# Block-causal attention with scores in both layouts and 65-column values, TensorE's tiles of a kind in one run

**Profiler page.** How to read it: one execution, slowest core, us unless ns; L and a number is a source line. 1 busy time by engine, 2 the same in 40 slices (tenths; PEclk the granted TensorE clock), 3 DMA queues, 4 the chain that set the end, 5 groups by cost and what they waited for, 6 DMA issues and landing times.

```text
span 1221.6 us, 19616 instructions
## 1 busy us (share of the span) xinstructions
PE 1206.6 (99%) x6612; PEld 1040.6 (85%) x6612; DVE 444.5 (36%) x1047; ACT 498.7 (41%) x1150; POOL 696.5 (57%) x629
## 2 busy tenths in 40 slices
PE   6999999999999999999999999999999999999998
PEld 5888888887768999999999999779998999999997
DVE  5777777774435223232323221233212112121211
ACT  3454445453114433443443443344344444444432
POOL 3337657472725666565666656435665665665664
PEclk9999999999999999999999999999999999999999
DMA  5336353631101000000000013200000000000000
GB/s 167 115 113 155 122 152 105 153 114 36 48 1 43 1 1 1 1 1 1 0 0 0 0 52 131 93 1 1 27 1 1 26 1 26 0 26 0 26 1 27
DMA packets 34637, 54.08 MB, mean 44 GB/s; under 512 B 3991, under 2 KB 13209, under 8 KB 34585
## 3 DMA queue, kind: packets, MB, share of 16 engines
q1 hardware_dynamic: 34296, 51.92, 14.3%
q10 hardware_dynamic: 288, 1.48, 0.3%
HBM read 43.95 MB, written 4.72 MB: 40 GB/s over the span
## 4 chain that ended last, share of the span: by engine, by line
PE 99%; SPq 0%; DMA 0%; DVE 0%; POOL 0%; issue 0%; POOLq 0%
PE scores_ps L405 33%; PE bank L419 33%; PE bank L293 13%; PE bank L278 5%; PE scores_ps L254 4%; PE scores_ps L1029 4%; PE bank L1048 2%; PE scores_ps L434 1%; PE scores_ps L246 1%; PE bank L543 1%; PE scores_ps L543 1%; PE bank L1051 1%; PE scores_ps L257 0%; PE bank L1017 0%; PE bank L529 0%; DMA k_raw<-kT 0%
## 5 line engine op out<-in xcount | busy, mean ns | idle before, releaser
L459 POOL TENSOR_TENSOR w_lo<-w_raw,w_hi 128x512 fp32r<-128x512 f32 x192 | 249.2, 1298 | 265.9 <-ACT w_hi L455 265.9
L490 DVE SCALAR_TENSOR_TENSOR h_lo<-scores_ps,h_hi 128x384 fp32r<-128x384 f32 x192 | 107.1, 558 | 545.3 <-ACT h_hi L486 545.3
L468 POOL TENSOR_TENSOR w_lo<-w_raw,w_hi 128x512 fp32r<-128x512 f32 x192 | 248.0, 1292 | 42.4 <-ACT w_hi L464 41.2
L405 PE MATMUL scores_ps<-inT_hi,w_hi 128*128 128x384 f32 x768 | 260.6, 339 | 0.0
L405 PE MATMUL scores_ps<-inT_hi,w_lo 128*128 128x384 f32 x768 | 258.7, 337 | 0.0
L405 PE MATMUL scores_ps<-inT_lo,w_hi 128*128 128x384 f32 x768 | 257.8, 336 | 0.0
L419 PE MATMUL bank<-w_hi,h_lo 128*128 128x512 f32 x576 | 227.8, 396 | 0.0
L419 PE MATMUL bank<-w_lo,h_hi 128*128 128x512 f32 x576 | 227.4, 395 | 0.0
L419 PE MATMUL bank<-w_hi,h_hi 128*128 128x512 f32 x576 | 224.9, 390 | 0.0
L486 ACT ACTIVATE h_hi<-scores_ps 128x384 fp32r<-128x384 f32 x192 | 94.5, 492 | 265.1 <-PE scores_ps L405 265.1
L464 ACT ACTIVATE w_hi<-w_raw 128x512 fp32r<-128x512 f32 x192 | 121.1, 631 | 155.4 <-PE bank L419 155.4
(11 more groups left out here) (96 smaller groups left out, 1212.5 us busy)
## 6 DMA issues: line engine op xcount, KB each, us to landing
q_raw<-qT SPq DMA_DIRECT2D x64, 144.0 KB, 2.8
k_raw<-kT SPq DMA_DIRECT2D x64, 144.0 KB, 2.9
v_sb<-v_tiles SPq DMA_DIRECT2D x16, 320.0 KB, 2.9
w_raw<-w1a SPq DMA_DIRECT2D x16, 256.0 KB, 3.1
w_raw<-w2a SPq DMA_DIRECT2D x16, 256.0 KB, 3.5
w_raw<-w1b SPq DMA_DIRECT2D x16, 256.0 KB, 2.7
w_raw<-w2b SPq DMA_DIRECT2D x16, 256.0 KB, 3.0
out<-x_flat SPq DMA_DIRECT2D x5, 768.0 KB, 3.5
```

The source lines that it names most:

```text
L405: m = nc.tensor.matmul(hid_ps[r][:, 0:CN], a[:, r, kd, :], b[:, parity, kd, :], start=kd == 0 and b is inT_hi and a is w1_hi, stop=kd == K ...
L459: nc.gpsimd.tensor_tensor(w1_lo[:, slab % 2, :, :], w1_raw[:, slab, :, :], w1_hi[:, slab % 2, :, :].bitcast(F32), ALU.subtract).then_inc(w ...
L468: nc.gpsimd.tensor_tensor(w2_lo[:, slab % 2, :], w2_raw[:, slab, :], w2_hi[:, slab % 2, :].bitcast(F32), ALU.subtract).then_inc(w2_lo_done, 1)
L490: nc.vector.scalar_tensor_tensor(h_lo[:, slab % 2, :], hid_ps[slab % 2][:, 0:CN], 0.0, h_hi[:, slab % 2, :].bitcast(F32), ALU.max, ALU.sub ...
```

**Starting point.**

| what | value |
|---|---|
| time, median of 3 runs | 1220.5 us (1220.06 to 1222.36) |
| profiled execution | span 1221.6 us, its own time not listed beside it |
| PE busy | 1206.6 us (99%) |
| VectorE, ScalarE, GpSimd busy | 444.5, 498.7, 696.5 us |
| granted TensorE clock | 1.00 in every stretch read |
| first score matmul | at 8.66 us |
| first matmul after attention (L1017) | at 299.36 us |

**Computes.**

```python
# q, k, v: (4, 8, 576, 64) float32; 32 heads
scores = (q @ k.T) / sqrt(64)
scores = where(row // 64 >= column // 64, scores, -1e9)     # block-causal, blocks of 64
scores = scores - max(scores, -1)
attn = exp(scores); attn = attn / (sum(attn, -1) + 1e-9)
x = (attn @ v) as (4, 576, 512)
u = x + real(fft(fft(x, axis=1), axis=2)); un = normalize(u)
x = u + relu(un @ w_ch1) @ w_ch2                            # 512 -> 2048 -> 512
u = x + low-rank mixing of x over the sequence (rank 32)
out = u + relu(u @ w_ch1') @ w_ch2'
```

**Change tried.** Scores are computed twice, with queries on the partitions (for the maxima alone) and with keys on the partitions (for the exponential, which then needs no transposes). Each matmul of 128 rows takes high and low parts, and a second one of 96 or 128 rows adds the remaining product, the block mask as rank-8 rows, and, with keys on the partitions, the row maxima, transposed by one TensorE transpose for a head. The values carry a 65th column of ones, whose product is the row sum. ScalarE now rounds queries and keys, a DMA copies the high parts, and GpSimd makes the low ones. TensorE does all five score tiles of the next head, then all five key tiles of this head, the transpose of the maxima, then all values. `x_raw` takes the attention's result, and GpSimd folds from it into `x_att`.

```diff
+        TILES = (4, 3, 2, 1, 0)
+        S_BANK = (0, 2, 0, 1, 2)
+        S_FREE = (-1, 0, 1, 1, 2)
...
+        def pe_scores(pe, u, n):
+            t = TILES[n]
...
+            if NT * u + S_FREE[n] > 0:
+                pe.wait_ge(max_done, NT * u + S_FREE[n])
+            a, b = query_start(t), query_start(t) + query_rows(t)
+            parts = [(0, S // 2), (S // 2, S)] if t == NT - 1 else [(0, max(HD + P * t, 256) if t else HD)]
+            for i, (c, d) in enumerate(parts):
+                for q, k, r in ((q_pair, k_pair, P), (q_mask, k_mask, MASK_ROWS)):
...
+                    m = nc.tensor.matmul(psum[S_BANK[n] + i][0:b - a, 0:d - c], queries, keys,
+                                         start=q is q_pair, stop=q is q_mask)
+            m.then_inc(s_done, 1)
...
+        def dve_split_max(dve, u):
...
+            nc.vector.tensor_copy(max_cols(u, 0), neg_max[:, u % 2, :]).then_inc(max_high, 1)
+            dve.wait_ge(max_high, u + 1)
+            nc.vector.tensor_tensor(max_cols(u, 1), neg_max[:, u % 2, :], max_cols(u, 0).bitcast(F32), ALU.subtract
+                                    ).then_inc(max_low, 1)
...
+        def dve_place_max(dve, u):
+            dve.wait_ge(mt_done, u + 1)
...
+            nc.vector.tensor_tensor(to[:, HD:S].rearrange("p (t c) -> p t c", c=P),
+                                    max_bank(u)[rows, :].unsqueeze(1).to_broadcast([MAX_ROWS, NT - 1, P]),
+                                    pick[rows, HD:S].rearrange("p (t c) -> p t c", c=P), ALU.mult)
...
+        ST_BANK = (3, 5, 3, 4, 5)
+        ST_FREE = (-1, 0, 1, 1, 2)
...
+        def pe_keys(pe, u, j):
+            o = operand(u)
+            if j == 0:
+                pe.wait_ge(mt_placed, u + 1)
+            if NT * u + ST_FREE[j] > 0:
+                pe.wait_ge(exp_done, NT * u + ST_FREE[j])
...
+                for k, q in ((k_pair, q_pair), (k_mask, q_mask)):
+                    keys, queries = k[:, o, a:b], q[:, o, c:d]
...
+            m.then_inc(st_done, 1)
...
+            nc.scalar.activation(dst, st_cols(j), ACT.Exp, scale=SCALE).then_inc(exp_done, 1)
...
+            pe.wait_ge(exp_done, NT * u + t + 1)
+            for j in range(t + 1):
+                a = prob_start(j) + P * (t - j)
+                m = nc.tensor.matmul(out_ps[u % 2][0:tile_rows(t), HDV * t:HDV * t + HDV],
+                                     prob[0:tile_rows(j), u % 2, a:a + tile_rows(t)],
+                                     v_sb[0:tile_rows(j), p % 2, j, h, :], start=j == 0, stop=j == t)
...
+                for u in range(UNITS):
+                    more = u + 1 < UNITS
+                    if more:
+                        dve_max(dve, u + 1, 0)
+                    if u:
+                        dve_normalize(dve, u - 1)
+                    if more:
+                        for n in range(1, NT):
+                            dve_max(dve, u + 1, n)
+                        dve_split_max(dve, u + 1)
+                        dve_place_max(dve, u + 1)
...
+                for u in range(UNITS):
+                    more = u + 1 < UNITS
+                    if more:
+                        for n in range(NT):
+                            pe_scores(pe, u + 1, n)
+                    for j in range(NT):
+                        pe_keys(pe, u, j)
+                    if more:
+                        pe_transpose_max(pe, u + 1)
+                    for t in range(NT):
+                        pe_values(pe, u, t)
...
+                for u in range(UNITS):
+                    if u and u + 3 < UNITS:
+                        act_round(act, u + 3)
+                    for j in range(NT):
+                        act_exp(act, u, j)
```

More of the change, by code:

```diff
@@ L49, with tile_start, query_rows, query_start @@
 CN = CT * P
-ORDER = (4, 0, 3, 1, 2)
 SCALE = HD ** -0.5
-MASKED = -1.0e9
+MASKED = -8.0e9
+SLOTS = 4
+HDV = HD + 1
+MASK_ROWS = 96
+MAX_ROWS = 2 * NT
 def tile_rows(t):
+    return min(P, S - P * t)
+def tile_start(t):
+    return P * t
+def query_rows(t):
     return HD if t == 0 else P
-def tile_start(t):
+def query_start(t):
     return 0 if t == 0 else HD + P * (t - 1)
+def prob_start(j):
+    return sum(S - P * n for n in range(j))
 def transform_tables():
@@ L91, in build @@
         x_flat = sb("x_flat", [P, NF, D])
-        w1_raw = sb("w1_raw", [P, SLABS, KD, P])
+        weights_late = ExitStack()
+        w1_first = sb("w1_first", [P, 4, KD, P], stack=weights_late)
+        x_raw = sb("x_raw", [P, 2, PPB, NT, P], stack=weights_late)
+        fold_mid = sb("fold_mid", [P, PPB, 2, P], stack=weights_late)
+        weights_late.close()
+        w1_raw = sb("w1_raw", [P, SLABS, KD, P])
+        weights_late = ExitStack()
+        prob = sb("prob", [P, 2, prob_start(NT)], stack=weights_late)
+        q_raw = sb("q_raw", [P, 2, S], stack=weights_late)
+        k_raw = sb("k_raw", [P, 2, S], stack=weights_late)
+        v_sb = sb("v_sb", [P, 2, NT, 2, HDV], stack=weights_late)
+        pick = sb("pick", [P, S], stack=weights_late)
+        weights_late.close()
         w2_raw = sb("w2_raw", [P, SLABS, D])
         ident = sb("ident", [P, P])
-        mask_rows = sb("mask_rows", [P, P], BF16)
-        mask_cols = sb("mask_cols", [P, HD], BF16)
+        neg_max = sb("neg_max", [P, 2, NT])
+        max_split = sb("max_split", [P, 2, P], F32R)
+        guarded = sb("guarded", [P, NT])
+        recip = sb("recip", [P, NT])
         early = ExitStack()
@@ L101, in build @@
         sin_seq = sb("sin_seq", [P, NT, HALF], stack=early)
-        fold_tmp = sb("fold_tmp", [P, 2, 2, P], stack=early)
-        fold_mid = sb("fold_mid", [P, 2, NT], stack=early)
         attention = ExitStack()
[L105 to L116, removed]
+        q_pair = sb("q_pair", [P, SLOTS, S], F32R, stack=attention)
+        k_pair = sb("k_pair", [P, SLOTS, S], F32R, stack=attention)
+        q_mask = sb("q_mask", [P, SLOTS, S], F32R, stack=attention)
+        k_mask = sb("k_mask", [P, SLOTS, S], F32R, stack=attention)
+        mask_raw = sb("mask_raw", [P, 2, S], stack=attention)
         attention.close()
@@ L161, in build @@
         load_qk = [sem(f"load_qk{i}") for i in range(2)]
[L162 to L172, removed]
+        load_v = [[sem(f"load_v{i}{h}") for h in range(2)] for i in range(2)]
+        tables_in, mix_in, xf_in, stored = map(sem, ("tables_in", "mix_in", "xf_in", "stored"))
+        w_in = [[sem(f"w_in{layer}_{j}") for j in range(SLABS)] for layer in range(2)]
+        passed = sem("passed")
+        small_tables, mask_in, pick_in, mask_done, rounded, split_done = map(
+            sem, ("small_tables", "mask_in", "pick_in", "mask_done", "rounded", "split_done"))
+        high_copied = [sem(f"high_copied{s}") for s in range(SLOTS)]
+        const_done, ones_done, cleared, s_done, max_done, max_high, max_low, mt_done, mt_placed = map(
+            sem, ("const_done", "ones_done", "cleared", "s_done", "max_done", "max_high", "max_low", "mt_done", "mt_placed"))
+        st_done, exp_done, pv_done, guard_done, recip_done, norm_done = map(
+            sem, ("st_done", "exp_done", "pv_done", "guard_done", "recip_done", "norm_done"))
+        folded, y_done, ev_even, ev_odd, nyq_done = map(
+            sem, ("folded", "y_done", "ev_even", "ev_odd", "nyq_done"))
         p_done, q_done, add_step, low_step, odd_copied, u_low_done, u_high_done = map(
@@ L197, in pass_by @@
             eng.sem_inc(passed, 1)
[L200 to L218, removed]
-            if t == NT - 1:
[L220 to L241, removed]
-            if t == 0:
[L244 to L309, removed]
-                for a, b, kr in parts:
-                    src = probT_ps[n % 2][0:kr, P * a:P * b].rearrange("p (j r) -> p j r", r=P)
-                    m = copy(probT[0:kr, kk % 2, blocks[0] + a:blocks[0] + b, 0:rows], src[:, :, 0:rows])
-                m.then_inc(done, 1)
@@ L362, in attention_loop, with operand, s_cols @@
-        def attention_loop(eng, step):
-            with eng.Fori(0, ATT_STEPS - 1) as i:
-                for k in range(STEP):
-                    step(i, k, STEP)
-            for k in range(STEP):
-                step(ATT_STEPS - 1, k, STEP - k)
+        def operand(u):
+            return u % SLOTS
+        TILES = (4, 3, 2, 1, 0)
+        S_BANK = (0, 2, 0, 1, 2)
+        S_FREE = (-1, 0, 1, 1, 2)
+        def s_cols(n):
+            t = TILES[n]
+            first = 512 * S_BANK[n]
+            if t == NT - 1:
+                return scores_ps[:, first:first + 1024].rearrange("p (a c) -> p a c", a=2)[:, :, 0:S // 2]
+            return scores_ps[0:query_rows(t), first:first + HD + P * t]
@@ new lines, in max_bank, with pe_transpose_max @@
+        def max_bank(u):
+            return out_ps[u % 2][:, 3 * P:4 * P]
+        def pe_transpose_max(pe, u):
+            pe.wait_ge(max_low, u + 1)
+            if u > 1:
+                pe.wait_ge(mt_placed, u - 1)
```

(284 more changed lines are left out.)

236 lines of the change are left out of this document (51 added, 185 removed).

**After the run.** Slower: a run takes 1.8% more time than it did.

The changed kernel took 1243.74 us (median, 1242.36 to 1245.83) beside 1221.43 us for the kernel before on the same chip. The ratio is 1.0178, with a 95% interval of 1.0162 to 1.0195: slower by about 22 us. The profiled execution took 1242.88 us and has a span of 1241.1 us, 19.5 us more than the span of before; the rest of the 22 us is spread over executions that were not traced, and nothing here explains it.

What follows compares the result with a forecast made beforehand. Attention was taken as bound by TensorE: 32 heads at 0.12 us more add 4 us, the longer start about 6 us, with later stages unchanged. Predicted 1230 us, 8 times in 10 between 1200 and 1256; slower by over 0.2% 0.57.

Steps and rivals of the forecast that it cites:

- the price of a head: Attention, one head on TensorE: matmul work of 6.6 us plus 2.6 us of waits and restarts, hence 9.2 us against 9.08.
- The head of before: Attention in the kernel before: 290.7 us of gapless TensorE work, taken as 9.08 us a head.
- Waits for the maxima and the exponential: TensorE stops before the third score tile (0.65 us lost), the fifth (1.0) and the third key tile (0.65).
- restarts: TensorE starting again after each of the three waits in a head, about 0.1 us each.
- Pure matmul work: TensorE's work in a head: transposes go (1.65 us), second scores add 1.8, values cost 2.8; about 6.6 us.
- The 30 value records: Value matmuls of a head with 65 columns: 2.8 us a head instead of at least 4.1.
- the lower bound of 0.07, time by columns: Lowest price of a 65-column value record, in us, if time goes by columns; the upper was 0.11, the transposes' floor.
- The start and the first head: Before and at the start of attention: rounding, a copy by DMA and an unoverlapped first head add about 6 us.

**Why the direction was right and the size was wrong.**

The forecast was slower, 1230 us, some 10 us above the kernel before; measured were 1243.74 beside 1221.43 us, 22 us more. The direction came from the mechanism that was named: TensorE must do less in a head, but waits for other engines take more than that back. The step that failed is the price of a head. The sum put it at 9.2 us beside 9.08, 4 us over 32 heads; in the traces a middle head went from 8.85 to 9.33 us, 15.4 us over 32 heads.

- **The main cause of the measured outcome is the order of TensorE's tiles.** With score and key tiles alternating, and not one matmul more or less, the kernel took 1190.2 us, 0.9738 of the kernel before, where the change as made takes 1.0178. So doing all tiles of a kind in one run costs 4.4% or some 54 us, and all else in the change saves about 31. A middle head takes 9.33 us with runs, 7.63 us alternating and 8.85 us before the change.
- **The head of before, put at 9.08 us: a mean, not a middle head.** It is the 290.7 us of attention over 32 heads, and 32 middle heads of 8.85 us make 283.2 of these; the other 7.5 us are the start and the end of attention. The 9.2 us for the new head was built for a middle one. So 0.23 of the 0.36 us that the forecast missed in a head come from the head of before and 0.13 from the new one.
- **Waits for the maxima and the exponential, put at 2.3 us a head and 0.3 for restarts: right in place, the waits too large.** In the timeline of a middle head the third score tile began 0.6 us later than the distance of matmuls in a row allows (0.65 was put in), the fifth 0.7 us (1.0) and the third key tile 0.5 us (0.65), 1.8 us in all. Moving the normalization behind the maxima shortened a head by 0.62 us, which shows that it was the normalization that the fifth tile waited for.
- **Pure matmul work, put at 6.6 us a head: too small.** What the waits leave of a head is 9.33 - 1.8 = 7.5 us. The same matmuls alternating leave 7.63 - 0.55 = 7.1 us, so about 0.5 us of the 7.5 belong to restarts and to the change from one run to the next, and 7.1 is the work that was put at 6.6. The 30 value records (two for each fp32 matmul) took 3.05 us where 2.8 was put in: those with 128 rows of queries take 0.107 to 0.109 us with 65 columns and with 33 alike, so the lower bound of 0.07, time by columns, did not exist. The transpose of the maxima took 0.26 us instead of 0.11. The price list, with each kind of matmul at its closest spacing, could have been tried on the kernel before: scores, transposes and values come to 1.8 + 1.65 + 4.1 = 7.6 us there, where a middle head took 8.85 with TensorE busy throughout. The Trainium skill's page "TensorE: Matmul & The Clock Gate", section "LDWEIGHTS (loading the stationary operand)", gives a weight load as its columns divided by 1.2 in ns, whatever the contraction; for 128 columns that makes an estimated 107 ns, and the 0.107 to 0.109 us of these records agree with it. The ten records of a head with 64 columns of weights took about (3.05 - 2.07 - 0.11) / 10 = 0.087 us each, more than the 53 ns that the same formula gives as an estimate, so the load alone does not price those.
- **Two errors nearly cancelled in the new head.** Work and restarts were put some 0.7 us too low and the waits 0.5 us too high, so that 9.33 us came out beside a forecast of 9.2. That closeness is luck.
- **The start and the first head, put at 6 us together: too large beside middle heads.** The start alone is 5.9 us later (first score matmul at 14.58 us instead of 8.66). What attention takes beyond 32 middle heads fell from 7.5 us to 304.4 - 32 x 9.33 - 2.2 = 3.6 us, so start and ends together add 2.0 us. Why they fell is not settled. The later start is in good part a queue: with four loads of values moved behind the first head's copies, the first score matmul began at 11.06 us, although only 1.85 us of that reached the first values.
- **Not foreseen: the clock.** In two of the 32 heads the granted clock dropped to its lower level and the head took 10.4 us, together the 2.2 us left out above. With 15.4 us for the middle heads and 2.0 us for start and ends this makes the 19.6 us between the two traces.
- **Busy TensorE is no proof of a bound.** PE was 99% busy before, 95% after and 97% in the alternating kernel, and these take 1221, 1244 and 1190 us. The Trainium skill's page "Trainium Kernel Development and Optimization", section "Performance Expectations", warns that matmul busy time is a bad metric for closeness to the roofline because matmuls are pipelined; the three traces agree in that the busy share does not follow the time.

**What to carry to other kernels.**

When an engine's work is regrouped by kind, add up not only its instructions but, for each buffer that is used twice within a run, the consumer's whole queue between the two uses: here one reduction, a normalization that happened to stand in line, and a second reduction. Interleaving two independent runs that use different banks gave back 54 us for the move of one loop. Compare a middle head with a middle head, not with a mean that holds the start and the end, and try a list of prices first on the kernel whose trace is at hand. For fp32 matmuls with 128 columns of weights, read the price of a narrow one from the narrowest rows at hand and not by scaling columns.

**What the runs showed of the hardware.**

The granted clock was not full throughout. The changed kernel's stretches around one of its two long heads (us; busy time of PE, PEld, DVE, ACT and POOL; granted clock, DMA share, GB/s):

```profile
196.00:199.00 3.00, 3.00 (x31) 2.80 (x30) 0.84 (x2) 1.13 (x2) 2.17 (x2) 1.00 0.62 167
199.00:202.00 3.00, 2.01 (x12) 1.42 (x11) 2.12 (x6) 0.00 (x0) 2.92 (x3) 1.00 0.32 80
202.00:206.00 4.00, 4.00 (x18) 3.13 (x18) 1.13 (x5) 1.62 (x4) 0.23 (x1) 0.57 0.68 178
206.00:209.00 3.00, 3.00 (x32) 2.86 (x30) 0.84 (x2) 1.57 (x5) 1.73 (x2) 1.00 0.26 62
```

After a stretch in which TensorE was busy for 2.0 of 3.0 us the clock was near its lower level (1.2 of 2.4 GHz) for some 4 us and then full again. The heads beside it had the same stretch and kept the full clock. With 33-column values the lower level came in half of the heads (0.52 from 140 to 158 us, where TensorE was busy for 17.84 of 18 us): with fewer columns in each value matmul the kernel took 1325.5 us instead of 1243.7. Why the level fell there, and in only two heads of the changed kernel, is not settled. Nor is it settled why executions of the kernel with the later normalization spread over 11 us, since their records list a mean clock of 1.000 each. And at the start the clock column shows 1.00 where it did not look so: the first four score matmuls of 288 columns took 1.31 us in the chain, the same four in the middle of attention 0.75 us; in the kernel before, four of 288 columns took 1.30 us at the start too.
